# Local attention and two feed-forward layers: half of the normalising from GpSimd to ScalarE, masks in two steps, another order at the end of layer three

### What does this kernel compute?

```python
k_sum = k.reshape(B, H, nb, 32, D).max(axis=3)       # nb = 24
v_sum = v.reshape(B, H, nb, 32, D).mean(axis=3)
scores_l = np.where(abs(i - j) < 16, scale * q @ k.T, -1e9)
scores_s = scale * q @ k_sum.T + log(32)
a = softmax(concat([scores_l, scores_s]))
x = (a @ concat([v, v_sum])).reshape(1536, 512)
xn = x / sqrt(mean(x * x) + 1e-6) * rms_g
x2 = (silu(xn @ w_gate) * (xn @ w_val)) @ w_out      # 512 -> 1536 -> 512
r = maximum(x2 @ w_in, 0)                            # 512 -> 2048
out = (s * (r * r) + b) @ moe2_w_out                 # 2048 -> 512
```

### What does the change do?

The masks of pairs 0 and 1 run in step 0 of a tile and those of pairs 2 and 3 in step 1 (one pair per step before). The exponentials follow in steps 1 and 2, the inverse sums in steps 2 and 4 (3 and 5 before). GpSimd normalises pairs 0 and 1 in steps 2 and 3; ScalarE normalises pairs 2 and 3 in step 4, with a semaphore of its own. The transposes stay at steps 5 and 7. At the end of layer three, ScalarE's and VectorE's rounding of wide parts 0 to 3 and of the last weights stands elsewhere in their queues, and TensorE does m3 and m4 of the last pair together, ahead of the outputs of parts 1 to 3.

```diff
@@ -47,8 +47,8 @@
     WARM, MASKS, SETUP = 1, 10, 17
     ZEROS = 9
 
-    S_AT, M_AT, E_AT = 0, (0, 1, 2, 3), (1, 2, 3, 4)
-    I_AT, N_AT, WINDOW_AT, T_AT = (3, 5), (3, 3, 5, 5), 8, (5, 5, 7, 7)
+    S_AT, M_AT, E_AT = 0, (0, 0, 1, 1), (1, 1, 2, 2)
+    I_AT, N_AT, WINDOW_AT, T_AT = (2, 4), (2, 3, 4, 4), 8, (5, 5, 7, 7)
     PV_AT, SQ_AT, XG_AT, RED_AT = (10, 0), (10, 0), (11, 4), (11, 1)
     ONES_AT, EPS_AT, POW_AT, SPREAD_AT, XN_AT = (15, 5), (15, 5), (15, 5), (17, 7), (18, 8)
 
@@ -148,6 +148,7 @@
         k_win_ready, sums_ready, sums_copied = sem("k_win_ready"), sem("sums_ready"), sem("sums_copied")
         scores_ready, masked, exp_done = sem("scores_ready"), sem("masked"), sem("exp_done")
         rowsum_fixed, rowinv_ready, normed = sem("rowsum_fixed"), sem("rowinv_ready"), sem("normed")
+        normed_late = sem("normed_late")
         p_turned, pT_even, pT_odd, pv_done = sem("p_turned"), sem("pT_even"), sem("pT_odd"), sem("pv_done")
         squared, sq_halved, sq_summed, meansq_ready = sem("squared"), sem("sq_halved"), sem("sq_summed"), sem("meansq_ready")
         eps_added, rstd_ready, rstd_spread, xg_ready, xn_ready = sem("eps_added"), sem("rstd_ready"), sem("rstd_spread"), sem("xg_ready"), sem("xn_ready")
@@ -201,6 +202,14 @@
         def side(tau):
 
             return 1 if tau == 1 else 0
+
+        def normed_until(tau, j):
+
+            if tau < TILES:
+                return normed, NPAIR * tau + j + 1
+            if j < 2:
+                return normed, NPAIR * TILES + 2 * (tau - TILES) + j + 1
+            return normed_late, 2 * (tau - TILES) + j - 1
 
         def on_side_until(tau):
 
@@ -531,7 +540,7 @@
                 last.then_inc(scores_ready, 1)
 
             def turn_probs(tau, j, bank):
-                pe.wait_ge(normed, NPAIR * tau + j + 1)
+                pe.wait_ge(*normed_until(tau, j))
                 both = probs_of(tau, j).rearrange("p e n -> p (e n)")
                 for part in range(3):
                     last = pe.transpose(bank[:, part * P:(part + 1) * P], both[:, part * P:(part + 1) * P], ident[:, :])
@@ -869,13 +878,10 @@
                 for t in (0, 1):
                     out_wide_tile(0, t)
                 m3(last)
-                for t in (0, 1):
-                    out_wide_tile(1, t)
-                for t in (0, 1):
-                    out_wide_tile(2, t)
                 m4(last)
-                for t in (0, 1):
-                    out_wide_tile(3, t)
+                for kt in range(1, KEPT):
+                    for t in (0, 1):
+                        out_wide_tile(kt, t)
 
             def outputs_wide():
                 pe.wait_ge(r12_done, PAIRS - PAIRS1 - 1)
@@ -1025,6 +1031,13 @@
                                           accum_out=row_sum[side(tau)][:, h:h + 1])
                 last.then_inc(exp_done, 1)
 
+            def normalise(tau, j):
+                act.wait_ge(rowinv_ready, 2 * tau + j // 2 + 1)
+                for e in range(2):
+                    h, p_h = 2 * j + e, probs_of(tau, j)[:, e, 0:KW]
+                    last = act.activation(p_h, p_h, ACT.Copy, scale=row_inv[side(tau)][:, h:h + 1])
+                last.then_inc(normed_late, 1)
+
             def copy_sums():
                 act.wait_ge(sums_ready, NPAIR)
                 act.activation(k_win[1][:, :, LW:KW], k_win[0][:, :, LW:KW], ACT.Copy).then_inc(sums_copied, 1)
@@ -1102,6 +1115,9 @@
                 for j in range(NPAIR):
                     for tau in at_step(s, E_AT[j]):
                         exp_pair(tau, j)
+                for j in range(2, NPAIR):
+                    for tau in at_step(s, N_AT[j]):
+                        normalise(tau, j)
                 for tau in values_at(s, XG_AT):
                     scale_g(tau)
                 if s == V_TURN_AT + 1:
@@ -1427,25 +1443,27 @@
                 g21(q - 2)
                 if q + 1 < PAIRS:
                     a_high(q + 1)
+                else:
+                    narrow_high(NARROW1)
+                    g_wide_high(0)
                 relu12(q - 1)
                 copy_u2(q)
                 square12(q - 1)
                 if q + 1 < PAIRS:
                     b_high(q + 1)
+                else:
+                    narrow_high(NARROW1 + 1)
                 g22(q - 1)
                 g11(q)
-                g12(q - 1)
-                if q == PAIRS - 2:
-                    g_wide_high(0)
-                    g_wide_high(1)
-                    narrow_high(NARROW1)
-                if q == PAIRS - 1:
-                    g_wide_high(2)
-                    g_wide_high(3)
-                    narrow_high(NARROW1 + 1)
+                if q + 1 < PAIRS:
+                    g12(q - 1)
             copy_u4(PAIRS - 1)
+            g_wide_high(1)
+            relu12(PAIRS - 1)
+            g12(PAIRS - 2)
+            g_wide_high(2)
+            g_wide_high(3)
             g21(PAIRS - 2)
-            relu12(PAIRS - 1)
             square12(PAIRS - 1)
             narrow_high(NARROW1 + 2)
             g22(PAIRS - 1)
@@ -1510,7 +1528,7 @@
                 total, inverse = row_sum[side(tau)][:, heads], row_inv[side(tau)][:, heads]
                 dve.wait_ge(exp_done, 2 * n)
                 if on_side_until(tau) > 0:
-                    dve.wait_ge(normed, NPAIR * (on_side_until(tau) - 1) + 2 * g + 2)
+                    dve.wait_ge(*normed_until(on_side_until(tau) - 1, 2 * g + 1))
                 dve.tensor_scalar(inverse, total, 1e-9, None, ALU.add).then_inc(rowsum_fixed, 1)
                 dve.wait_ge(rowsum_fixed, n)
                 dve.reciprocal(inverse, inverse).then_inc(rowinv_ready, 1)
@@ -1999,20 +2017,19 @@
                     b_low(q + 1)
                 if q + 2 < PAIRS:
                     mix(q + 2)
-                if q == PAIRS - 2:
+                if q == PAIRS - 1:
+                    narrow_low(NARROW1)
                     g_wide_low(0)
-                    g_wide_low(1)
-                    narrow_low(NARROW1)
-                if q == PAIRS - 1:
-                    g_wide_low(2)
-                    g_wide_low(3)
                     narrow_low(NARROW1 + 1)
                 c21(q - 1)
                 relu_square(q - 1, 21)
             c22(PAIRS - 1)
             relu_square(PAIRS - 1, 22)
+            g_wide_low(1)
+            g_wide_low(2)
             c21(PAIRS - 1)
             relu_square(PAIRS - 1, 21)
+            g_wide_low(3)
             narrow_low(NARROW1 + 2)
             narrow_low(NARROW1 + 3)
             for kt in range(KEPT, F2):
@@ -2079,7 +2096,7 @@
 
             def attention_steps(s):
 
-                for j in range(NPAIR):
+                for j in range(2):
                     for tau in at_step(s, N_AT[j]):
                         normalise(tau, j)
                 for tau in at_step(s, WINDOW_AT):
```

### What did one profiled run look like?

One profiled execution on the slowest core, in us unless ns is written; L12 is line 12 of the kernel. 1 busy time (PEld: TensorE's weight loads), 2 busy tenths in 40 slices (PEclk: granted clock), 3 DMA queues, 4 the chain that ended last, 5 costly groups with the idle time before them and its releaser, 6 DMA issues.

```text
span 625.9 us, 9127 instructions
## 1 busy us (share of the span) xinstructions
PE 610.6 (98%) x3225; PEld 501.5 (80%) x3225; DVE 407.6 (65%) x758; ACT 299.2 (48%) x618; POOL 107.2 (17%) x180
## 2 busy tenths in 40 slices
PE   9999999999997899999999999999999999899997
PEld 5798888878786777888888888888888887788886
DVE  8998767654387667857887878843488785543311
ACT  5865444533455544045454456613158878542211
POOL 6734325246316142000000000000000000000000
PEclk9999999999999989999999999999999999999999
DMA  9961731224332213122212123110202033300003
GB/s 313 294 198 35 244 90 52 88 89 136 107 105 68 68 34 102 63 106 68 64 38 68 53 82 102 34 35 3 99 2 67 35 102 101 96 7 1 0 1 134
DMA packets 25292, 52.88 MB, mean 84 GB/s; under 512 B 7584, under 2 KB 11808, under 8 KB 25248
## 3 DMA queue, kind: packets, MB, share of 16 engines
q1 hardware_dynamic: 24096, 50.21, 25.2%
q10 hardware_dynamic: 1152, 2.10, 0.9%
HBM read 49.16 MB, written 3.15 MB: 84 GB/s over the span
## 4 chain that ended last, share of the span: by engine, by line
PE 81%; issue 11%; POOL 4%; ACT 2%; DVE 1%; DMA 1%; POOLq 0%; ACTq 0%; DVEq 0%
PE mlp L584 11%; PE mlp L585 11%; PE mlp L586 11%; PE scores L584 4%; PE scores L585 4%; PE scores L586 4%; PE mlp L822 2%; PE mlp L821 2%; POOL probs L2054 2%; PE mlp L820 2%; POOL w_hi L2078 2%; PE attn_out L584 1%; PE attn_out L586 1%; PE attn_out L585 1%; PE turns L537 1%
## 5 line engine op out<-in xcount | busy, mean ns | idle before, releaser
L584 PE MATMUL mlp<-x_hi,w_hi 128*128 128x512 f32 (+1 forms) x192 | 71.2, 371 | 0.0
L585 PE MATMUL mlp<-x_lo,w_hi 128*128 128x512 f32 (+1 forms) x192 | 68.7, 358 | 0.0
L586 PE MATMUL mlp<-x_hi,w_lo 128*128 128x512 f32 (+1 forms) x192 | 68.7, 358 | 0.0
L2054 POOL TENSOR_SCALAR probs<-probs,row_inv 128x184 f32<-128x184 f32 x88 | 44.4, 524 | 98.8 <-DVE row_inv L1516 98.8
L584 PE MATMUL mlp<-parts,w_hi 128*128 128x512 f32 x132 | 51.5, 390 | 0.0
L586 PE MATMUL mlp<-parts,w_lo 128*128 128x512 f32 x132 | 51.4, 389 | 0.0
L1476 DVE TENSOR_TENSOR w_lo<-w_raw,w_hi 128x1024 fp32r<-128x1024 f32 x36 | 48.0, 1334 | 2.8 <-POOL w_hi L2078 2.8
L1757 DVE TENSOR_TENSOR hid_rounded<-hid,x_rows_rounded 128x1024 fp32r<-128x1024 f32 x16 | 19.4, 1224 | 45.0 <-ACT x_rows_rounded L1262 45.0
L2078 POOL TENSOR_SCALAR w_hi<-w_raw 128x1024 fp32r<-128x1024 f32 x36 | 41.3, 1152 | 28.6 <-PE mlp L586 17.0
L1024 ACT ACTIVATE probs<-probs,neg_max 128x184 f32<-128x184 f32 x88 | 38.4, 439 | 14.8 <-DVE neg_max L1503 14.5
L584 PEld LDWEIGHTS mlp<-x_hi,w_hi 128*128 128x128 f32 x192 | 36.6, 191 | 6.4 <-issue 1.6
(11 more groups left out here) (318 smaller groups left out, 1586.3 us busy)
## 6 DMA issues: line engine op xcount, KB each, us to landing
w_raw<-in_w_up SPq DMA_DIRECT2D x40, 512.0 KB, 3.5
w_raw<-in_w_down SPq DMA_DIRECT2D x16, 512.0 KB, 3.5
w_raw<-in_w_down SPq DMA_DIRECT2D x8, 384.0 KB, 3.1
w_raw<-in_w_down_pairs SPq DMA_DIRECT2D x6, 512.0 KB, 3.6
qT<-in_q_t SPq DMA_DIRECT2D x11, 256.0 KB, 4.7
kT<-in_k_t SPq DMA_DIRECT2D x4, 464.0 KB, 4.9
kT<-in_k_t SPq DMA_DIRECT2D x4, 400.0 KB, 5.5
v_all<-in_v_win SPq DMA_DIRECT2D x6, 256.0 KB, 6.8
```

Source lines behind the costliest of these rows:

```text
L584: pe.matmul(acc, wh, hi, start=first, stop=False, skip_group_check=onto)
L585: pe.matmul(acc, wh, lo, start=False, stop=False, skip_group_check=onto)
L586: return pe.matmul(acc, wl, hi, start=False, stop=final, skip_group_check=onto)
L2054: last = pool.tensor_scalar(p_h, p_h, row_inv[side(tau)][:, h:h + 1], 0.0, ALU.mult, ALU.add)
```

### What were the times without the change?

| | before |
|---|---|
| median of the timed runs | 627.71 us |
| time of the profiled execution | 627.74 us |
| its span | 625.9 us |
| TensorE matmul busy | 610.6 us (98%) |
| VectorE busy | 407.6 us (65%) |
| ScalarE busy | 299.2 us (48%) |
| GpSimd busy | 107.2 us (17%) |
| GpSimd normalising, one head of 128x184 (L2054) | 88 times, mean 524 ns |
| ScalarE exponential, the same size (L1024) | 88 times, mean 439 ns |
| ScalarE rounding of a wide part, 128x1024 (L1262) | 16 times, mean 1057 ns |
| VectorE low part of it (L1757) | 16 times, mean 1224 ns |

### What was predicted before the run?

The prediction took the kernel as bound by TensorE, busy 98% of the span. It summed 627.7 - 5.0 (GpSimd waits) - 1.3 (clock) - 0.5 (end of layer three) = 620.9 us, range 618.3 to 624.6.

### What happened to the run time?

New time over old: 0.995, so faster.

The changed kernel takes 624.66 us (median of four runs, 624.01 to 625.55), the kernel before 627.8 us on the same terms: a ratio of 0.995, interval 0.9933 to 0.9968. It is 3.1 us faster where 6.8 were forecast, and just outside the range, whose upper end was 624.6 us: two of the four runs (624.01 and 624.18 us) lie inside it, two (625.14 and 625.55 us) above.

A forecast was written before the change was run, and what follows sets the result against it.

The forecast's parts named there:

- TensorE bounds, so only its waits count: Whole kernel: TensorE is busy 98% of the span, so only its waits can be won.
- The waits for GpSimd's pairs: Attention of tiles 4 to 11: transposes of probabilities wait 7.1 us for GpSimd's normalised pairs; 5.0 us counted as won.
- ScalarE's four new operations per tile counted as free: Tiles 4 to 11: ScalarE, busy 48%, takes four operations of about 0.43 us, pairs turned three steps later; no term.
- the way to the slower side: Eight tiles: ScalarE stands at normalising for inverse sums, tanh and relu late, clock falls; about 629.5 us, slower 0.04.
- The clock: After the last GpSimd wait: 4 us at granted clock 0.57 lose 1.7 us; 1.3 us counted as won.
- The end of layer three: Waits of 0.5 and 1.8 us for ScalarE's fourth-tile copy go, about 1 us each for parts 2, 3 come; 0.5 won.
- the attention part: Tiles 4 to 11: the forecast's 5.0 us from waits for GpSimd's pairs and 1.3 us from the clock.

### Why the forecast came out too fast

The gain was 3.1 us, about half of the 6.8 us forecast, mainly because of one thing: ScalarE executes its queue in order and stood up to 3.4 us at its new normalising for VectorE's inverse sums (the reciprocals of the softmax row sums), with the copies that free the PSUM banks of the transposes behind it. TensorE waited 3.8 us for these copies; the kernel before has no listed wait of this kind. With the normalising moved one step later, behind those copies, and nothing else changed, the kernel took 618.73 us instead of 624.66 us.

**TensorE bounds, so only its waits count: right.** It was busy 98% of the span before and after.

**The waits for GpSimd's pairs: right.** The forecast won 5.0 of 7.1 us; they fell to 1.9 us, so 5.2 us were won. It said that masks, exponentials, sums and normalising of the first two pairs come one step forward; by the diff only the sums, the mask and exponentials of pair 1 and the normalising of pair 0 do, and pair 1 is still normalised in step 3. Of the 1.9 us left, 1.7 us are waits for pair 1, 0.71 us of them in the last tile.

**ScalarE's four new operations per tile counted as free: this step failed.** The sum has no term for them. The forecast asked when the normalised pairs 2 and 3 are needed (three steps later, with room) and how busy ScalarE is (48% of the span). It did not ask what stands behind the new operations in ScalarE's queue. In step 4 they stand ahead of the copies of pairs 0 and 1, and they need VectorE's inverse sums, which stand behind three large operations there. New waits of 3.8 us came from that, 5.3 us with what follows them, in tiles 7, 10 and 11.

Of the two causes for the lateness, standing and added work, the standing is the larger: with the inverse sums one step earlier and ScalarE's order untouched, the waits fell to 0.7 us and the time to 620.21 us. What is left, 1.5 us against 618.73 us, belongs to the standing that remained (up to 1.9 us) and to the added work together; no run splits it. That the inverse sums are late is harmless by itself: with the normalising behind the copies they were just as late against TensorE, and the waits were gone.

The forecast did name ScalarE standing for the inverse sums as the way to the slower side, but with four masks in two steps as the reason, tanh and relu as victims, 629.5 us and a chance of 0.04. The standing was there; in the last tile the masks had long ended, the sums stood behind three other VectorE operations, and the victims were the copies. So it was a cost inside the gain and not an alternative to it. In the Trainium skill, the page "TensorE: Matmul & The Clock Gate" (section "Architectural detail: the array is 16× 32×32, not 1× 128×128") calls ScalarE's and VectorE's queues strict FIFO; the traces agree, with the copy of a bank turned at 214.94 us starting at 220.69 us.

**The clock: right in size, for another reason.** After the last tile's wait the kernel before runs 4 us at a granted clock of 0.57; the forecast called that a loss of 1.7 us beside the waits and took 1.3 us as won. TensorE's rows of the kernel before, tile 10 at full clock and tile 11 with the low clock, show that the low clock stood in the place of a wait:

```profile
191.87 0.52 PE L537 MATMUL turns<-ident,probs 128*128 128x128 f32 x3 [1.51 <-POOL probs L2054]
197.39 0.52 PE L537 MATMUL turns<-ident,probs 128*128 128x128 f32 x3 [1.25 <-POOL probs L2054]
198.60 0.32 PE L573 MATMUL scores<-ident,rstd 128*128 128x128 f32 x1
...
217.67 0.52 PE L537 MATMUL turns<-ident,probs 128*128 128x128 f32 x3 [1.52 <-POOL probs L2054]
223.38 0.49 PE L537 MATMUL turns<-ident,probs 128*128 128x128 f32 x3
224.41 0.32 PE L573 MATMUL scores<-ident,rstd 128*128 128x128 f32 x1
```

From the first to the last of these rows both tiles take the same, 6.73 and 6.74 us. At full clock TensorE waited another 1.25 us for GpSimd; at the low clock it arrived when the pairs were ready. The run times fit: two runs of the kernel before with a mean clock of 1.0 took 627.61 and 628.04 us, no less than most with 0.996 or 0.997 (627.55 to 628.06 us). So the gain came from the earlier pairs, and the clock by itself would have given nothing there. Where no wait stands behind it the low clock does cost: two traces with the same attention part, one with a low stretch behind a 1.6 us wait and one without, differ by 1.7 us. One of four runs of the changed kernel had a mean clock of 0.997. With the normalising behind the copies four runs spread over 0.6 us, and their mean clock was 0.999 to 1.0.

**The end of layer three: right.** About 0.5 us was forecast, since the roundings of parts 2 and 3 would now be waited for about 1 us each. The waits measured 0.97 and 0.85 us in place of 0.5 and 1.8 us, and the kernel before with the new end alone took 627.41 against 628.04 us.

**The sum.** 6.3 us were forecast for the attention part. It could have won 8.6 us (181.9 us from tile 4's scores to layer four before, 173.3 us with the normalising behind the copies) and won 3.3 us in the trace (178.6 us): without the new waits the forecast would have been 2.3 us too careful here. With 0.5 us at the end, and 1.2 us lost at the start of that one execution outside the change, this is the 2.6 us between the two profiled executions. Why the start varied was not tested. The 3.1 us are between medians, and two of the changed kernel's four runs were faster than the profiled one by 1.0 to 1.1 us; the shares above are those of the two traces.

### What carries over to other kernels?

When an operation moves to another engine's queue, ask two things of the new place: what it waits for there, and which buffer is freed by the instructions behind it. In this kernel an engine that is half idle was no home for an operation that arrives before its input, with bank-freeing copies behind it; one step later in the program was worth 5.9 us, twice the whole change. Reordering an end to remove a wait only helps by the difference to the next wait: here 2.3 us became 1.8.

### What did the runs show of the hardware?

In the changed kernel's trace VectorE and GpSimd seem to have held each other up. A VectorE operation on 128x4 values, 0.17 us in the median of its 24, took 1.01 us (216.45 to 217.46 us) and ended with GpSimd's rounding that ran from 215.97 to 217.44 us. One head normalised by GpSimd took 1.91 us, against a median of 0.42 us in the kernel before, and ended 0.2 us after VectorE's low weights (214.57 to 215.79 us), which followed on another VectorE operation (213.90 to 214.65 us). It is the last head of pair 1, for which TensorE waited 0.71 us:

```profile
214.08 1.91 POOL L2071 TENSOR_SCALAR probs<-probs,row_inv 128x184 f32<-128x184 f32 x1
215.97 1.47 POOL L2095 TENSOR_SCALAR w_hi<-w_raw 128x1024 fp32r<-128x1024 f32 x1
```

The Trainium skill, page "SBUF — State Buffer", section "Who interferes with whom", says that the two share a port pair as an exclusive lock and that, where a VectorE instruction needs the shared ports, one of them blocks for the other's whole instruction; these rows agree in time, though no row shows which ports an instruction used. ScalarE's head of the same size took 0.43 us in every tile (0.432 to 0.451 us over 32).
